# Layer 1's loops over half batches written out on all engines

### What does this kernel compute?

```python
a = softmax(phi, axis=2)                        # (8, 8, 576, 32), over the sequence
a = a / (np.sum(a, axis=2, keepdims=True) + 1e-09)
k_m = np.einsum('bhsm,bhsd->bhmd', a, k)        # q, k, v: (8, 8, 576, 64)
v_m = np.einsum('bhsm,bhsd->bhmd', a, v)
attn = softmax(scale * np.matmul(q, k_m.transpose(0, 1, 3, 2)))
x = np.matmul(attn, v_m)                        # -> (4608, 512), heads side by side
# layer 1
h = x @ w_in                                    # (512, 2048)
g = np.where(h > 0.0, h, np.exp(np.minimum(h, 0.0)) - 1.0)
x = g @ w_out                                   # (2048, 512)
# layer 2, with its own w_in and w_out
h = x @ w_in
g = h * np.clip(h + 3.0, 0.0, 6.0) / 6.0
out = g @ w_out
```

### Which lines change?

On all five engines the loop over layer 1's halves 2 to 13 (on SyncE, the loop over its stores and loads) becomes a Python loop, so that each half stands in the program once with constants in place of the register. GpSimd's last of the `ones` fills, which the register loop could not leave out, falls away, and the one wait that counts it is lowered by one. Layer 2 is untouched.

```diff
--- before.py
+++ after.py
@@ -461,9 +461,8 @@
                 attention(1, stage, B_)
             half(0, 0, True)
             half(1, 1, True)
-            with pe.Fori(2, UNITS1 - 2, 4) as u:
-                for i in range(4):
-                    half(u + i, (2 + i) % 4, True)
+            for u in range(2, UNITS1 - 2):
+                half(u, u % 4, True)
             half(UNITS1 - 2, 2, False)
             half(UNITS1 - 1, 3, False)
             whole(0, 0, first=True)
@@ -515,7 +514,7 @@
 
             def split_in_hi(f):
                 if f == 0:
-                    act.wait_ge(ones_made, GROUPS + 1)
+                    act.wait_ge(ones_made, GROUPS)
                 act.wait_ge(w2_in_loaded[f // QS], 16)
                 cols = slice(f * P, (f + 1) * P)
                 nc.scalar.copy(w_in_hi[:, :, cols], w_in_raw[:, :, cols]).then_inc(w2_in_hi_made, 1)
@@ -598,9 +597,8 @@
                     item(int(stage == S_EXP), int(stage == S_EXP), HID)
             half(0, 0, True)
             half(1, 1, True)
-            with act.Fori(2, UNITS1 - 2, 4) as u:
-                for i in range(4):
-                    half(u + i, (2 + i) % 4, True)
+            for u in range(2, UNITS1 - 2):
+                half(u, u % 4, True)
             half(UNITS1 - 2, 2, False)
             half(UNITS1 - 1, 3, False)
             whole(0, first=True)
@@ -735,9 +733,8 @@
                     item(int(stage == S_NORM), int(stage == S_NORM), HID)
             half(0, 0, True)
             half(1, 1, True)
-            with dve.Fori(2, UNITS1 - 2, 4) as u:
-                for i in range(4):
-                    half(u + i, (2 + i) % 4, True)
+            for u in range(2, UNITS1 - 2):
+                half(u, u % 4, True)
             half(UNITS1 - 2, 2, False)
             half(UNITS1 - 1, 3, False)
             whole(0, 0, first=True)
@@ -786,7 +783,7 @@
                         for stage in stages_at(f):
                             if stage == S_NORM:
                                 normalise(u + AHEAD, A)
-                                if not isinstance(u, int) or u + AHEAD + 1 < GROUPS:
+                                if u + AHEAD + 1 < GROUPS:
                                     ones(u + AHEAD + 1, A)
                     if first:
                         split_out_lo(f, 0)
@@ -811,9 +808,8 @@
             ones(2, A)
             half(0, 0, True)
             half(1, 1, True)
-            with pool.Fori(2, UNITS1 - 2, 4) as u:
-                for i in range(4):
-                    half(u + i, (2 + i) % 4, True)
+            for u in range(2, UNITS1 - 2):
+                half(u, u % 4, True)
             half(UNITS1 - 1, 3, False)
             for f in range(6, FC):
                 split_out_lo(f, 1)
@@ -895,10 +891,9 @@
             loads_behind(3, 4, 0)
             store1(1)
             loads_behind(4, 5, 1)
-            with sp.Fori(3, UNITS1 - 4, 2) as u:
-                for i in range(2):
-                    store1(u + i - 1)
-                    loads_behind(u + i + AHEAD, u + i + AHEAD + 1, i)
+            for u in range(3, UNITS1 - 3):
+                store1(u - 1)
+                loads_behind(u + AHEAD, u + AHEAD + 1, (u + 1) % 2)
             store1(UNITS1 - 4)
             store1(UNITS1 - 3)
             sp.wait_ge(item_done, ITEMS)
```

### Where does the old version spend its time?

The page is one execution under the profiler, slowest core; times in us unless marked ns, Lnnn a source line. Parts: engine busy times, 40 slices in busy tenths (PEclk is TensorE's granted clock), DMA queues, the critical chain, the costliest instruction groups (busy, mean ns, idle before and its releaser), DMA issues.

```text
span 1591.4 us, 25313 instructions
## 1 busy us (share of the span) xinstructions
PE 1546.1 (97%) x10096; PEld 1363.4 (86%) x10096; DVE 645.8 (41%) x1163; ACT 648.6 (41%) x1363; POOL 133.4 (8%) x99
## 2 busy tenths in 40 slices
PE   4799999999999999999999999999999999999999
PEld 3698999989899898999988888878888888888887
DVE  3455555555555556554433222322222222322222
ACT  2565555555555555555742222222222222222222
POOL 0330000000000000000642010101001010101000
PEclk9799999999999999999999999999999999999999
DMA  9423222223222123204220101000010101010000
GB/s 244 127 65 68 53 62 51 54 55 68 53 66 63 29 64 68 53 16 148 75 89 0 54 1 54 0 27 28 0 53 2 54 0 54 0 55 1 27 1 27
DMA packets 178121, 79.91 MB, mean 50 GB/s; under 512 B 152400, under 2 KB 160592, under 8 KB 178000
## 3 DMA queue, kind: packets, MB, share of 16 engines
q1 hardware_dynamic: 168528, 76.07, 18.1%
q10 hardware_dynamic: 9472, 2.07, 0.9%
HBM read 59.24 MB, written 18.87 MB: 49 GB/s over the span
## 4 chain that ended last, share of the span: by engine, by line
PE 91%; ACT 3%; DVE 2%; issue 1%; ACTq 1%; SPq 1%; POOL 0%; DMA 0%; DVEq 0%
PE ps L263 29%; PE ps L265 28%; PE ps L264 28%; PE ps L319 2%; PE ps L290 2%; PE ps L335 1%; SPq L827 1%; PE ps L308 1%; DVE g L676 1%; ACT g L530 1%; ACT g L528 1%; DVE w_lo L668 1%; ACTq L591 0%; ACT w_hi L510 0%; PE ps L325 0%
## 5 line engine op out<-in xcount | busy, mean ns | idle before, releaser
L263 PE MATMUL ps<-g_hi,w_out_lo 128*128 128x288 f32 x1024 | 317.5, 310 | 1.3 <-POOL w_out_lo L755 0.7
L264 PE MATMUL ps<-g_lo,w_out_hi 128*128 128x288 f32 x1024 | 302.6, 295 | 0.0
L265 PE MATMUL ps<-g_hi,w_out_hi 128*128 128x288 f32 x1024 | 302.4, 295 | 0.0
L542 ACT ACTIVATE g<-ps,one_half 128x512 f32<-128x512 f32 x144 | 99.3, 690 | 470.0 <-PE ps L265 470.0
L689 DVE SCALAR_TENSOR_TENSOR g<-g,ps 128x512 f32<-128x512 f32 x144 | 99.1, 688 | 455.0 <-ACT g L542 455.0
L265 PE MATMUL ps<-x_hi,w_in_hi 128*128 128x512 f32 x576 | 224.1, 389 | 3.7 <-issue 3.7
L263 PE MATMUL ps<-x_hi,w_in_lo 128*128 128x512 f32 x576 | 224.1, 389 | 0.0
L264 PE MATMUL ps<-x_lo,w_in_hi 128*128 128x512 f32 x576 | 224.1, 389 | 0.0
L263 PE MATMUL ps<-w_out_hi,g_lo 128*128 128x512 f32 x576 | 224.1, 389 | 0.0
L264 PE MATMUL ps<-w_out_lo,g_hi 128*128 128x512 f32 x576 | 224.1, 389 | 0.0
L265 PE MATMUL ps<-w_out_hi,g_hi 128*128 128x512 f32 x576 | 224.1, 389 | 0.0
(11 more groups left out here) (108 smaller groups left out, 1905.6 us busy)
## 6 DMA issues: line engine op xcount, KB each, us to landing
layer_out<-y_sb SPq DMA_DIRECT2D x16, 576.0 KB, 3.4
x_raw<-layer_out SPq DMA_DIRECT2D x9, 1024.0 KB, 6.8
kv<-in_k SPq DMA_DIRECT2D x60, 144.0 KB, 3.4
kv<-in_v SPq DMA_DIRECT2D x60, 144.0 KB, 3.4
q<-in_q SPq DMA_DIRECT2D x60, 144.0 KB, 2.9
w_in_raw<-in_moe_w_in SPq DMA_DIRECT2D x8, 1024.0 KB, 11.5
w_out_raw<-in_moe_w_out SPq DMA_DIRECT2D x8, 1024.0 KB, 6.2
out<-out_sb SPq DMA_DIRECT2D x8, 1024.0 KB, 5.1
```

Source lines behind the costliest of these rows:

```text
L263: nc.tensor.matmul(dst, a_lo, b_hi, start=first, stop=False)
L264: nc.tensor.matmul(dst, a_hi, b_lo, start=False, stop=False)
L265: return nc.tensor.matmul(dst, a_hi, b_hi, start=False, stop=last)
L542: nc.scalar.activation(g2[f % 2][:], hid(f, BLOCK), ACT.Relu, bias=one_half[:, 0:1], scale=1.0 / 6.0).then_inc(e_made, 1)
```

### How fast was the old version?

| | us |
|---|---|
| median of 3 runs | 1591.58 |
| lowest and highest | 1590.13, 1594.7 |
| the profiled execution's own time | 1593.15 |
| its span in the profile | 1591.4 |
| TensorE matmul busy | 1546.1 (97%) |
| TensorE weight load busy | 1363.4 (86%) |
| VectorE busy | 645.8 (41%) |
| ScalarE busy | 648.6 (41%) |
| GpSimd busy | 133.4 (8%) |

### What happened to the run time?

Change in run time: -0.65%.

| | before | after |
|---|---|---|
| median of 6 runs, us | 1591.65 | 1582.49 |
| lowest and highest | 1590.13, 1594.78 | 1581.28, 1583.84 |
| span of the profiled execution | 1591.4 | 1582.1 |
| TensorE matmul busy | 1546.1 | 1544.8 |
| weight load, VectorE, ScalarE busy | 1363.4, 645.8, 648.6 | 1361.5, 645.7, 648.7 |

The ratio after to before is 0.9935, with a 95% interval of 0.9925 to 0.9945: faster by 9.2 us or 0.65%. The work of every engine is the same to within 2 us; what went is time in which TensorE stood still or ran at a lower clock.

What follows compares the result with a forecast made beforehand. TensorE was taken to set the time, so only its standstills for the loop could be saved: 1591.6 - 6.8 (two returns) - 0.3 (leaving the loop) = 1584.5 us; the forecast was 1584.6 us, range 1581.5 to 1590 us.

Steps and rivals of the forecast that it cites:

- What bounds the kernel: Layer 1: TensorE sets the time, busy for 49.48 of 49.60 us, so only its standstills for the loop can be saved.
- The price of layer 1's two returns: TensorE going back in layer 1's loop costs 2.3 and 4.5 us, 6.8 us together, saved by straight code.
- a drop of the granted clock: Layer 1's second return costs more than its wait, as the clock falls to 0.97 behind it; both go.
- Constants in place of registers bring nothing by themselves: Layer 1: straight code ahead of the loop takes 49.75 us between marks, as many as inside it; no gain or cost.
- Leaving the loop: End of layer 1's loop: leaving it costs perhaps 0.3 us, an estimate, which straight code saves.
- Layer 2 keeps its loops, and with them its returns: Layer 2: its loops are untouched, so its returns at 1.23 and 1.45 us stay; no change.
- the strongest way to a loss: Programs move in memory: layer 2's three returns cost 4.5 us instead of about 1.2, straight fetching stalls TensorE; then 1594 us.

Runs made afterwards that it cites:

- with 96 added: The kernel after with 96 waits that are already met added at the head of TensorE's program, where it is idle: 1581.97 us.
- VectorE alone looped: The kernel after with VectorE's loop over layer 1's halves put back, the other engines staying straight: 1583.93 us, ratio to before 0.9941.

### Why was the prediction right in its direction and too small in its size?

The forecast was 1584.6 us, 7.0 us less than before; measured were 9.2 us less, 1582.5 us. That the miss is no larger is in part luck: of two terms put at nothing, one was 3.7 us of gain and the other 1.2 us of loss.

What bounds the kernel: right. TensorE is busy for 1545 of 1582 us after the change as well, and writing out layer 1 on TensorE alone gave 1582.45 us, as fast as the whole change. With TensorE's loop alone put back the kernel took 1594.6 us, no less than the kernel before in the same runs (1593.0).

The price of layer 1's two returns, put at 6.8 us from like stretches with and without a return: right. After the change both stretches take 49.8 us instead of 51.9 and 54.1. That a good part of the second was a drop of the granted clock was right too. What the comparison could not show is that VectorE's own return is worth 1.1 us each time and hides behind TensorE's: with TensorE alone straight it stays, with VectorE alone looped it is there again.

"Constants in place of registers bring nothing by themselves": here a term was sized at zero that is +1.2 us in the profile. The prediction read that 49.75 us ahead of the loop are as many as inside it, 49.60. Most of that 0.15 us was the loss, and it repeats in each pair of halves: 49.8 us in the kernel after. Its cause is ScalarE: with constants its wait for TensorE moves into an instruction of its own ahead of the activation, which in most steps then starts 82 or 83 ns after the signal in place of 22 or 23. With two lines exchanged so that the activation itself waits for TensorE the pace came back (1.4 us between first and last mark).

Leaving the loop, put at 0.3 us as an estimate: nothing. The way from the last mark to the end, in which the loop was left, took 908.5 us before and takes 904.8 now, and the 3.7 us between them are layer 2's waits.

"Layer 2 keeps its loops, and with them its returns": this is the step that failed, and the largest one. The loops stayed and the three waits of 1.0 to 1.45 us, 3.7 us in all, went. The waits never belonged to the loop as such but to where it lies. TensorE gets its program in pieces of 256 instructions (62 packets for 15,970 of them with 96 added); the untouched loop began 12 to 13 instructions ahead of the end of such a piece before the change, and 28 ahead after it. With 12 or 13 TensorE reaches the next piece before it is there, with 28 it does not: in the late returns the next piece could be run 2.5 to 3.3 us after the first load of the turn, 1.2 to 1.5 us after its packet had landed, and the 28 instructions keep TensorE busy for 2.6 us. Adding 16 instructions that do nothing at the head of the new program, which puts the loop back to the old place, brought three waits of 1.4 us back and the time to 1588.1 us; 24 made them 2.1 to 2.8 us. Shifting the old program by 192, so that its loop touched seven pieces and was not fetched anew, removed them too; it took the kernel from 1593.7 to 1588.3 us, to which shorter returns in layer 1 also contributed. The prediction named this mechanism, but only as the strongest way to a loss, and not as one to a gain: a change of length draws the place of everything behind it anew, and the old place was a bad one.

So the main cause of the gain is TensorE's returns, all five: 6.8 us for the two in layer 1, removed by writing them out, and 3.7 us for the three in layer 2, removed by the shift; 1.2 us of it are given back by ScalarE's waits. The sum, 9.3 us, is the difference of the spans. Open is why the granted clock fell behind one return of layer 1 and not behind the other, why TensorE stands still at layer 1's returns although they go to a place 95 instructions ahead of a piece's end, and why shifting the old program also made these returns cheaper (1.9 and 1.8 us, with no drop of the clock, and waits that the profile puts down to VectorE).

### What carries over to other kernels?

Price a loop's return on the bounding engine by two stretches of equal work, one with and one without it, and do the same for every loop behind the change: when the length of a program changes, the price of later loops can go either way by a microsecond or more each turn. Count the bounding engine's instructions (a plain float32 product that is no transpose counts twice here) and place a loop of this length (1,576 instructions) so that it touches seven pieces, or failing that its start well ahead of the end of a fetched piece; a few met waits at an idle place are enough to move it. A loop as long as layer 1's here, thirteen pieces and more, waited although its start lay well ahead; there writing it out is what helped. In straight code the order of two waits is not free: on an engine that feeds the bounding one, write the wait for the signal that comes last so that it stays on the working instruction, and look in the trace where it went.

### What did the runs show of the hardware?

- A loop of 1,576 instructions on TensorE turned four times without a single fetch of program when it touched seven pieces of 256 instructions (62 packets in the whole execution), and was fetched anew in every turn when it touched eight (89 packets).
- In layer 2's loop fetching anew costs nothing by itself: 28 instructions ahead of a piece's end no wait, 12 or 13 ahead 1.0 to 1.45 us, about 4 ahead 2.1 to 2.8 us. TensorE went on 1.2 to 1.5 us after a packet of program had landed. In layer 1's loop of 3,468 instructions it waited 2.1 and 2.7 us, 95 instructions ahead.
- A wait of 1.5 to 2.7 us at a return was followed in two of six returns of layer 1 by a granted clock of 0.50 for 3.4 us, which cost about 1.7 us each time. With 24 instructions added it also fell behind the second of layer 2's returns (mean 0.72 from 1226 to 1232 us).
- ScalarE's wait for TensorE in an instruction of its own ahead of the activation, in place of one on the activation itself, cost 0.2 us in each stretch of 49.6 us between marks and under 0.1 us in each of 44.2 us.
